# Tile 0's later units loaded through ScalarE's queue, and the preparation of layer 2 begun in the first pair

### What does this kernel compute?

```python
def _attn_ref(q, k, v):            # batch 8, heads 8, sequence 576, head 64
    ...
    scores = scale * np.matmul(q_c, k_c.transpose(0, 1, 2, 4, 3))
    scores = scores - np.max(scores, axis=-1, keepdims=True)
    attn = np.exp(scores)
    attn = attn / (np.sum(attn, axis=-1, keepdims=True) + 1e-09)
    out = np.matmul(attn, v_c)
    ...

def _moe_ref(x, w_gate, w_val, w_out):
    g = x @ w_gate
    silu = g * (1.0 / (1.0 + np.exp(-g)))
    val = x @ w_val
    return (silu * val @ w_out).astype(np.float32)

def _moe2_ref(x, w_gate, w_val, w_out, rms_g):
    rms = np.sqrt(np.mean(x * x, axis=-1, keepdims=True) + 1e-06)
    xn = x / rms * rms_g
    ...                            # the same layer on xn
```

### What does the change do?

Units 5 to 11 are loaded by transfers that ACT issues (`load_unit`) in place of SyncE; unit 4 stays with SyncE. The 12 summed down items of layer 1 come in the first pair as before (four from block 0, two each from blocks 2, 4, 6 and 8); behind each of the last four twos, two items of layer 2 are put in the same period, so that the later periods are 16 in place of 18, and in pair 3 (and 4) they stand at f = 0, 2 and 6. The first pair's sums for items 26 and 27 are done two and three steps earlier. The low split of every item of the last six periods is DVE's. In tile 0's stage GpSimd makes the sums of chunk f + 2 ahead of a low split from f = 8 on. At the tail DVE splits S1 ahead of the first `gather` of the left-over down steps.

```diff
@@ -65,15 +65,20 @@
 up_sums = lambda layer, f: [(layer, "u", f, c, True) for c in range(2)]
 down_sums = lambda layer, *steps: [(layer, "d", s, 0, True) for s in steps]
-PREP = [p for f in range(FC) for p in up_sums(0, f)] + down_sums(0, *range(FC))
+SECOND_LAYER = [(1, kind_, f_, c_, sums_) for f_ in range(FC) for kind_, c_ in (("u", 0), ("u", 1), ("d", 0)) for sums_ in (False, True)]
+PREP = [p for f in range(FC) for p in up_sums(0, f)] + down_sums(0, 0, 1, 2, 3)
+for m_ in range(1, 5):
+    PREP += down_sums(0, 2 * m_ + 2, 2 * m_ + 3) + SECOND_LAYER[2 * m_ - 2:2 * m_]
+PREP += SECOND_LAYER[8:]
 FROM_ODD, ODD_LOADS = 2 * FC, (24, 25)
-for f_ in range(FC):
-    for kind_, c_ in (("u", 0), ("u", 1), ("d", 0)):
-        PREP += [(1, kind_, f_, c_, False), (1, kind_, f_, c_, True)]
 PREP_RING = 4
-PREP_PERIODS = [FC * q + f for q, fs in ((1, range(0, 10, 2)), (2, range(0, 10, 2)), (3, range(0, 10, 2)), (4, (2, 4, 6))) for f in fs]
+PREP_PERIODS = [FC * q + f for q, fs in ((1, range(0, 10, 2)), (2, range(0, 10, 2)), (3, (0, 2, 6)), (4, (0, 2, 6))) for f in fs]
+FROM_PERIODS = len(PREP) - 4 * len(PREP_PERIODS)
+FROM_NORM = len(PREP) - 4 * 6
 
 
 def prep_steps():
@@ -83,21 +88,25 @@
     steps = {}
     for k in range(FROM_ODD, len(PREP)):
         if k in ODD_LOADS:
-            n, e = 0, k - ODD_LOADS[0]
-            at = (None, 3, 5, 6, 7)
-        elif k < 36:
-            m, e = divmod(k - ODD_LOADS[1] - 1, 2)
-            n, at = 2 * m, (2, 7, 8, 9, 11)
+            e = k - ODD_LOADS[0]
+            n, at = 0, (None, 3 + e, 5 + e, 6 + e, 7 + e)
+        elif k < ODD_LOADS[1] + 3:
+            e = k - ODD_LOADS[1] - 1
+            n, at = 0, (2 + e, 5, 7 + e, 8 + e, 10 + e)
+        elif k < FROM_PERIODS:
+            m, nth = divmod(k - ODD_LOADS[1] - 3, 4)
+            n, at = 2 * m + 2, ((1, 5, 7, 8, 10), (2, 7, 8, 9, 11), (2, None, 8, 9, 11), (2, 8, 9, 10, 12))[nth]
         else:
-            (m, nth), e = divmod(k - 36, 4), 0
-            n = PREP_PERIODS[m]
-            at = ((1, None, 6, 8, 10), (1, 5, 7, 9, 11), (2, None, 8, 9, 11), (2, 8, 9, 10, 12))[nth]
-        steps[k] = [None if a is None else 7 * n + a + e for a in at]
+            m, nth = divmod(k - FROM_PERIODS, 4)
+            n, at = PREP_PERIODS[m], ((1, None, 6, 8, 10), (1, 5, 7, 9, 11), (2, None, 8, 9, 11), (2, 8, 9, 10, 12))[nth]
+        steps[k] = [None if a is None else 7 * n + a for a in at]
     return steps
 
 
 PREP_STEPS = prep_steps()
 PREP_LOAD, PREP_SUM, PREP_HI, PREP_LO, PREP_STORE = range(5)
+PREP_LO_ON_DVE = [k % 2 == 0 or k >= FROM_NORM for k in range(len(PREP))]
+PREP_LO_COUNT = [sum(on == PREP_LO_ON_DVE[k] for on in PREP_LO_ON_DVE[:k + 1]) for k in range(len(PREP))]
 PREP_STORED = [32 * (k // PREP_RING + 1) for k in range(len(PREP))]
 PREP_LOADED = [16 * sum(j >= FROM_ODD for j in range(k % PREP_RING, k + 1, PREP_RING)) for k in range(len(PREP))]
 PREP_SUMS = [8 * (k // 2 + 1) if k < FROM_ODD else 4 * sum(p[4] for p in PREP[:k + 1]) for k in range(len(PREP))]
@@ -459,7 +468,7 @@
             def store_prep(k):
                 layer, kind, f, c, sums = PREP[k]
                 b = k % PREP_RING
-                sp.wait_ge(prep_lo_pool if k % 2 else prep_lo_dve, k // 2 + 1)
+                sp.wait_ge(prep_lo_dve if PREP_LO_ON_DVE[k] else prep_lo_pool, PREP_LO_COUNT[k])
                 to = wu_kept[layer, f, :, c, :, :] if kind == "u" else wd_kept[layer, f, :, :, :]
                 for rows, places in SUMS_PUT if sums else BLOCKS_PUT:
                     sp.dma_start(to[:, :, places], prep[:, b, :, rows, :].bitcast(fp32).rearrange("p z r n -> p z (r n)"))\
@@ -517,17 +526,11 @@
             load_v(UNITS)
             load_odd_up(0, 3)
             for f in range(FC):
-                if f == 0:
-                    load_qk(UNITS + 1)
-                    load_v(UNITS + 1)
                 store_odd_up(f)
                 if f == 0:
                     load_down(1)
                 elif f + 3 < FC:
                     load_odd_up(0, f + 3)
-                if f + 2 < 2 * UNITS:
-                    load_qk(UNITS + f + 2)
-                    load_v(UNITS + f + 2)
                 if f == FC - 2:
                     load_up(0)
                 if f % 2:
@@ -1041,7 +1044,7 @@
                     for u in unit_steps(n, i, 5):
                         divide(u)
                     for k in preps(n, i, PREP_LO):
-                        if k % 2 == 0:
+                        if PREP_LO_ON_DVE[k]:
                             split_prep_lo(k)
                     for m, _ in norms(n, i, "low"):
                         sq_low(m)
@@ -1069,10 +1072,11 @@
             for f in range(FC):
                 left = left_steps(2 * f) + left_steps(2 * f + 1) if f < 2 else []
                 for at, (d, j) in enumerate(left[:7]):
+                    if f == 0 and at == 0:
+                        split_h_lo(g, "S1")
                     if j:
                         gather(d, j)
                     if f == 0 and at == 1:
-                        split_h_lo(g, "S1")
                         split_h_lo(g, "S2")
                     if f == 0 and at == 3:
                         split_h_lo(g, "12")
@@ -1253,8 +1257,17 @@
                     act.wait_ge(odd_out_done, KC * layer + dc + 1)
                     act.activation(acc[:, 0, dc, :], odd_out[dc][:, :], ACT.Copy).then_inc(odd_staged, 1)
 
+            def load_unit(u):
+                b, gone = qk_of(u), before(u, qk_of)
+                act.wait_ge(pv_done, gone + 1)
+                act.dma_start(q_bufs[b], q_in[u, :, :]).then_inc(qk_loaded[b], 16)
+                act.dma_start(kp_bufs[b], k_in[u, :, :]).then_inc(qk_loaded[b], 16)
+                act.dma_start(v_bufs[b], v_in[u, :, :]).then_inc(v_loaded[b], 16)
+
             for u, r in FIRST_ACT:
                 (soft_exp, turn, odd_x_high)[r](u)
+                if r == 2 and u < 3:
+                    load_unit(UNITS + 1 + u)
                 if (u, r) in ((2, 0), (1, 1)):
                     split_up_hi(r)
             split_down_hi(0)
@@ -1277,6 +1290,8 @@
                         split_prep_hi(k)
                 if 1 <= f <= 2 * UNITS:
                     keep_x(UNITS + f - 1)
+                if f < UNITS:
+                    load_unit(2 * UNITS + f)
                 if f + 2 < FC:
                     split_up_hi(f + 2)
                 for j in {9: (2,), 11: ODD_X[0]}.get(f, ()):
@@ -1464,10 +1479,12 @@
                     split_prep_lo(1)
                 if f % 2 == 0 and f:
                     split_down_lo(f // 2)
-                if f + 1 < FC:
+                if f + 1 < FC and f < 8:
                     split_prep_lo(2 * f + 3)
                 if f + 2 < FC:
                     sum_odd_up(f + 2)
+                if f + 1 < FC and f >= 8:
+                    split_prep_lo(2 * f + 3)
 
             for n in range(BLOCKS):
                 q, f = divmod(n, FC)
@@ -1491,7 +1508,7 @@
                     for k in preps(n, i, PREP_SUM):
                         sum_prep(k)
                     for k in preps(n, i, PREP_LO):
-                        if k % 2:
+                        if not PREP_LO_ON_DVE[k]:
                             split_prep_lo(k)
                     for step in range(7):
                         for m, half in norms(n, i, "square", step):
```

### What did one profiled run look like?

One profiled execution on the slowest core, in us unless ns is written; L12 is line 12 of the kernel. 1 busy time (PEld: TensorE's weight loads), 2 busy tenths in 40 slices (PEclk: granted clock), 3 DMA queues, 4 the chain that ended last, 5 costly groups with the idle time before them and its releaser, 6 DMA issues.

```text
span 1694.6 us, 26909 instructions
## 1 busy us (share of the span) xinstructions
PE 1665.6 (98%) x9379; PEld 1358.5 (80%) x9379; DVE 1163.5 (69%) x1688; ACT 860.8 (51%) x1435; POOL 865.6 (51%) x770
## 2 busy tenths in 40 slices
PE   7999999999999999999999999999999999999999
PEld 5777788888888888887778888888888888888787
DVE  5766676876778766867796678767875787565611
ACT  5774665566656666544454545444444444434311
POOL 4676545465555455476755773545445544533200
PEclk9999999999999999999999999999999999999999
DMA  8999876699978988698868986765576556655772
GB/s 295 363 319 354 299 256 231 213 371 321 317 237 306 358 305 282 233 380 302 275 230 303 314 281 208 269 218 193 188 265 216 192 186 239 211 192 191 252 230 79
DMA packets 281126, 443.76 MB, mean 262 GB/s; under 512 B 15136, under 2 KB 171808, under 8 KB 279840
## 3 DMA queue, kind: packets, MB, share of 16 engines
q1 hardware_dynamic: 280992, 442.04, 76.4%
HBM read 352.32 MB, written 89.65 MB: 261 GB/s over the span
## 4 chain that ended last, share of the span: by engine, by line
PE 49%; DVE 2%; issue 0%; ACT 0%; DVEq 0%
PE up_b L687 12%; PE up_e L687 8%; PE up_a L687 8%; PE dn_b L718 6%; PE dn_e L718 4%; PE dn_a L718 4%; PE up_e L728 2%; PE up_a L728 2%; PE dn_a L750 0%; PE dn_b L750 0%; PE dn_e L750 0%; PE att L750 0%; DVE acc L957 0%; DVE xraw L972 0%; DVE h_sum L925 0%
## 5 line engine op out<-in xcount | busy, mean ns | idle before, releaser
L687 PE MATMUL up_b<-x_hi,wu 128*128 128x512 f32 x1152 | 402.1, 390 | 0.0
L687 PE MATMUL up_e<-x_hi,wu 128*128 128x512 f32 x768 | 274.9, 399 | 0.0
L687 PE MATMUL up_a<-x_hi,wu 128*128 128x512 f32 x768 | 267.7, 389 | 0.0
L957 DVE TENSOR_TENSOR acc<-dn_b,acc 128x512 f32<-128x512 f32 x256 | 176.0, 688 | 121.4 <-PE dn_b L718 120.8
L687 PEld LDWEIGHTS up_b<-x_hi,wu 128*128 128x128 f32 x1152 | 216.5, 188 | 45.8 <-DVE h_odd L908 0.5
L718 PE MATMUL dn_b<-h_hi,wd 128*128 128x512 f32 x576 | 224.6, 390 | 0.5 <-DVE acc L957 0.4
L687 PE MATMUL up_b<-x_lo,wu 128*128 128x512 f32 x576 | 224.2, 389 | 0.0
L1195 ACT ACTIVATE gate<-up_b 128x512 f32<-128x512 f32 x96 | 57.4, 598 | 312.6 <-PE up_b L687 312.6
L957 DVE TENSOR_TENSOR acc<-dn_e,acc 128x512 f32<-128x512 f32 x176 | 120.9, 687 | 128.8 <-PE dn_e L718 128.3
L687 PEld LDWEIGHTS up_e<-x_hi,wu 128*128 128x128 f32 x768 | 144.6, 188 | 32.1
L687 PEld LDWEIGHTS up_a<-x_hi,wu 128*128 128x128 f32 x768 | 144.2, 188 | 30.1
(11 more groups left out here) (242 smaller groups left out, 3532.9 us busy)
## 6 DMA issues: line engine op xcount, KB each, us to landing
wu<-wu_kept SPq DMA_DIRECT2D x96, 1024.0 KB, 5.7
wu<-wu_kept SPq DMA_DIRECT2D x96, 768.0 KB, 7.2
wd<-wd_kept SPq DMA_DIRECT2D x96, 512.0 KB, 4.8
wd<-wd_kept SPq DMA_DIRECT2D x108, 384.0 KB, 6.6
wu_kept<-prep SPq DMA_DIRECT2D x96, 256.0 KB, 4.9
wd_kept<-prep SPq DMA_DIRECT2D x48, 256.0 KB, 3.8
prep_raw<-wu_in SPq DMA_DIRECT2D x48, 256.0 KB, 7.0
wu_kept<-ow SPq DMA_DIRECT2D x12, 768.0 KB, 5.1
```

The costliest lines, as they stand in the source:

```text
L687: mm = pe.matmul(up_ps[BANK_OF[i]][:, :], wu[:, slot, c, wp, W_AT[i], :], (x_hi, x_lo)[xp][:, i, c, :], start=OPENS[i] and c == 0 and z == ...
L957: dve.tensor_tensor(to, dn_ps[of][:, :], to, ALU.add).then_inc(acc_done, 1)
```

### What were the times without the change?

| | |
|---|---|
| median of 3 runs | 1691.22 us (1689.44 to 1696.3) |
| the profiled execution | 1696.34 us, span 1694.6 us |
| TensorE (PE) busy | 1665.6 us, 98% of the span |
| DVE busy | 1163.5 us, 69% |
| ACT busy | 860.8 us, 51% |
| GpSimd (POOL) busy | 865.6 us, 51% |
| mean rate of all transfers | 262 GB/s |

### What was expected?

TensorE was taken to bound the kernel; 2.5 + 1 + 1.5 + 0.5 + 0.5 - 1 = 5 us won, so 1691.2 - 5 = 1686.2 us, between 1681.0 and 1691.5.

### Faster or slower?

New time over old: 0.9979, so close to no change.

Over 20 runs each the changed kernel takes 1689.64 us (1687.41 to 1692.08), the kernel before 1693.55 us (1689.44 to 1696.3). The ratio is 0.9979, with a 95% interval of 0.9973 to 0.9985: 3.6 us faster, between 2.5 and 4.6. The two profiled executions lie further apart, 1696.34 and 1687.41 us, since the one of before was the slowest of its 20 runs and the one of after the fastest of its own.

What follows compares the result with a forecast made beforehand.

Steps and rivals of the forecast that it cites:

- The bound: Whole kernel: TensorE busy 1665.6 of 1694.6 us, leaving about 29 us idle, plus lowered clock, to win.
- the start of layer 2: From 860 to 870 us: two periods leave that pair, DVE takes over low splits; 0.5 us won.
- The tail: End of the kernel: splitting S1 earlier takes part of 5.1 us of h_lo waits; 0.5 us won.
- 2.5 us of shorter waits: Tile 0's first layer: SyncE's queue freed of unit loads, sums before the last chunks' low split; 2.5 us won.
- 1 us of clock: From 135 to 140 us, clock at 0.79: less TensorE idle time there saves 1 us more.
- The sums ahead of the first products: From 170 to 180 us: two sums come before the first products instead of after; 1.5 us won.
- The cost of the fuller first pair: First pair: eight more items, four of them with sums; 1 us lost.
- The rival: First pair's four fuller periods delay h_lo: up to 15 us lost, 1700 us; slower by over 0.5% given 0.04.

Runs made afterwards that it cites:

- loads alone: The kernel before with only units 5 to 11 loaded by ACT's transfers: 1692.89 us against 1693.77 us, ratio 0.9996.
- changed, loads back: The changed kernel with the unit loads put back to SyncE: 1689.34 us against 1693.77 us of the kernel before, ratio 0.9973.

### Why was the prediction right in direction and wrong in its terms?

**What sets the outcome.** The main cause of the 3.6 us is pair 3, the last pair of layer 1, blocks 36 to 48: it takes 174.0 us where it took 178.8 (from the start of ACT's copy of `up_b` that opens one block to that of another). The preparation had five periods there and now has three, because eight items of layer 2 were put into the first pair. With the new preparation alone, and all else as before, the kernel took 1690.44 us against 1693.77 us, and pair 3 took 173.8 us. In the three kernels profiled with the old preparation pair 3 took 177.7 to 178.8 us, in the five with the new one 173.8 to 174.9 us.

In that pair GpSimd also squares x for the norm and DVE inverts and normalizes. Both therefore came late to the sums of h that open each pair of blocks, and to h_lo, the low part of h, which the matmuls of the down product need. TensorE's waits of the kernel before from 700 to 895 us, and then of the changed one:

```profile
PE dn_e L718 <- DVE h_lo L941: 4.0, 4, 1.9
PE dn_b L718 <- DVE acc L957: 0.4, 1, 0.4
```

```profile
PE up_b L690 <- DVE h_odd L911: 0.9, 1, 0.9
```

The same pair as a window of before and of the changed kernel (stretch, its length, then the busy us of PE, weight loads, DVE, ACT and GpSimd with their instructions, clock, DMA share, GB/s):

```profile
712.00:891.00 179.00, 174.57 (x763) 142.28 (x762) 138.37 (x178) 88.12 (x150) 121.45 (x113) 1.00 0.86 297
```

```profile
707.80:881.80 174.00, 173.12 (x761) 142.43 (x761) 137.54 (x180) 85.00 (x142) 99.91 (x87) 1.00 0.77 269
```

GpSimd has 121.45 - 99.91 = 21.5 us less to do there, and DVE about the same. The longest wait shows how this worked before. GpSimd from 767 us (start, us, line, operation), and DVE behind it:

```profile
767.17 3.00 POOL L1410 TENSOR_TENSOR prep<-prep_raw,prep 128x512 fp32r<-128x512 f32 x2
770.12 1.30 POOL L1434 TENSOR_TENSOR h_lo<-h_even,h_hi 128x512 fp32r<-128x512 f32 x1
771.37 1.30 POOL L1415 TENSOR_TENSOR h_odd<-gate,h_odd 128x512 f32<-128x512 f32 x1
```

```profile
772.70 1.76 DVE L925 TENSOR_TENSOR h_sum<-h_even,h_odd 128x512 f32<-128x512 f32 x1 [3.09 <-POOL h_odd L1415]
...
776.91 1.44 DVE L941 TENSOR_TENSOR h_lo<-h_sum,h_hi 128x512 fp32r<-128x512 f32 x2
```

Two low splits of the preparation, 3.00 us, stood ahead of GpSimd's product; DVE idled 3.09 us for it, and its h_lo, which TensorE was waiting for, came later. In the changed kernel no split stands ahead of GpSimd's h_lo and product, and DVE idles 0.46 us:

```profile
763.08 1.30 POOL L1449 TENSOR_TENSOR h_lo<-h_even,h_hi 128x512 fp32r<-128x512 f32 x1
764.34 1.80 POOL L1430 TENSOR_TENSOR h_odd<-gate,h_odd 128x512 f32<-128x512 f32 x1
```

```profile
766.17 1.77 DVE L928 TENSOR_TENSOR h_sum<-h_even,h_odd 128x512 f32<-128x512 f32 x1 [0.46 <-POOL h_odd L1430]
```

The splits' move to DVE is not needed: with it undone, pair 3 still took 174.2 us. In that kernel the two splits stand ahead of the product again and DVE idles 2.66 us:

```profile
760.75 2.99 POOL L1425 TENSOR_TENSOR prep<-prep_raw,prep 128x512 fp32r<-128x512 f32 x2
```

TensorE's longest wait for h_lo in the pair is 0.6 us there and not 1.9. So at this place the splits are not the whole cause. GpSimd's sums of the preparation, ahead of them in its list, began 13.9 us behind the start of block 38 in that kernel and 15.2 us in the one before, as the transfer they wait for landed sooner. With only GpSimd's order in tile 0's stage changed, and the preparation as before, they began after 14.1 us, the wait was 0.9 us, and pair 3 took 177.7 us. In all eight kernels blocks 38 to 41, in which this place lies, take 44.7 to 46.5 us, and the old and the new preparation overlap in part (45.4 to 46.5 against 44.7 to 45.9 us). The rest of the pair does not depend on it: blocks 41 to 48 take 103.1 to 103.5 us in the three kernels with the old preparation and 100.2 to 100.6 us in the five with the new one. So 3.3 us of the 4.8 are shown to be the preparation's, and of the 1.5 us in blocks 38 to 41 part hangs on when one load lands; why that differs stayed open.

At the end of the pair there is no period at f = 8 any more, and that is the likely cause there, argued from the lists and not tested by itself. DVE of before there, with the normalization and two splits in one heap:

```profile
850.91 0.63 DVE L873 TENSOR_TENSOR prep<-prep_raw,prep 128x512 fp32r<-128x512 f32 x1
851.46 2.56 DVE L966 RECIPROCAL kp<-kp 128x128 f32<-128x128 f32 x3
...
859.11 3.17 DVE L972 SCALAR_TENSOR_TENSOR xraw<-xraw,rms_g,kp 128x512 f32<-128x512 f32 x2
...
867.05 1.47 DVE L941 TENSOR_TENSOR h_lo<-h_sum,h_hi 128x512 fp32r<-128x512 f32 x2
```

DVE of the changed kernel at the same work has the last two normalizing instructions done in 2.04 us in place of 3.17. Behind the start of block 45 (846.9 us before, 839.4 us here) they end after 13.1 us in place of 15.4, and h_lo begins after 18.4 us in place of 20.2; it is 18.4 us also with the splits put back on GpSimd:

```profile
850.43 2.04 DVE L975 SCALAR_TENSOR_TENSOR xraw<-xraw,rms_g,kp 128x512 f32<-128x512 f32 x2
...
857.76 1.47 DVE L944 TENSOR_TENSOR h_lo<-h_sum,h_hi 128x512 fp32r<-128x512 f32 x2
```

**The bound was right.** TensorE is busy 98 to 99% of the span, and the idle time it had left, with what the lowered clock costs, was the most that a change of order could win.

**The term that was mis-sized.** The prediction gave 0.5 us to "the start of layer 2", read from 860 to 870 us. It failed twice. The place was wrong: layer 2 begins with block 48, at 891 us of the span, and not near 855 us as the text ahead of the prediction has it; that window is the end of pair 3. And it priced one wait of four: the h_lo waits between 768 and 868 us come to 4.0 us, and pair 3 was 4.8 us too long. The prediction had the total of the waits for h_lo, 5.1 us, in its rows and booked it under the tail, at 0.5 us. Only 0.7 us of it lay in the tail. Asking when the waits fall would have corrected both.

**The tail.** 0.5 us were forecast for splitting S1, one of the sums of h, earlier. From block 60 on the two traces agree within 0.1 us, so it gave nothing that can be seen: the wait of 0.7 us for h_lo there became two, of 0.8 and 0.2 us.

**Tile 0's stage.** 2.5 us of shorter waits and 1 us of clock were forecast. The waits did shrink: the one ahead of the last chunk's matmuls went from 2.0 us to 0.5 us, only where loads and GpSimd's order were both changed. Whether the time followed is open. The stage ahead of block 0 of before as a window, its row in the columns given above:

```profile
0.00:148.50 148.50, 132.21 (x1245) 103.71 (x1245) 101.21 (x164) 95.79 (x153) 97.19 (x93) 0.97 0.95 327
```

For every kernel profiled, the length of this stage, how long the granted clock was at its lower level (1.2 GHz) in it, and how long TensorE was idle (length less busy time), in us:

| kernel | length | at the lower clock | TensorE idle |
|---|---|---|---|
| before | 148.5 | 10.2 | 16.3 |
| preparation alone | 144.4 | 0 | 17.0 |
| loads alone | 143.4 | 0 | 16.3 |
| GpSimd's order alone | 145.4 | 6.8 | 14.4 |
| changed, loads back | 145.6 | 3.4 | 16.3 |
| changed | 143.4 | 3.4 | 13.8 |
| changed, low splits back | 142.1 | 0 | 14.8 |
| changed, early sums back | 146.3 | 10.2 | 14.6 |

Before and the preparation alone have the same code in this stage, and 4.1 us between them. Length less idle time less half of the time at the lower clock gives 126.6 to 127.9 us in all eight. So 3.4 us of the 5.1 us by which the changed kernel's stage is shorter are clock, and this clock can't be credited to the change: the low stretch from 137.9 to 141.3 us, which was to give 1 us, is missing with the preparation alone too. TensorE is idle 13.8 to 14.8 us in the three kernels with both parts and 16.3 and 17.0 us in the two with neither, which is the size that was forecast; GpSimd's order without ACT's loads has 14.4 us in one kernel and 16.3 us in another, so single traces don't settle it. Nor do the runs show a gain here. With time multiplied by mean granted clock, an estimate of the time at full clock, the changed kernel averages 1686.0 us and before 1689.6 and 1688.5 us in two sets: the 3.9 us that the stages behind block 0 give use that up. The preparation alone stands at 1688.2 us, loads alone at 1688.9 and GpSimd's order alone at 1688.4, with standard errors of 0.3 to 0.5 us.

**The sums ahead of the first products.** 1.5 us were forecast, 0.2 us were lost (two of GpSimd's sums of the preparation moved ahead of the first products; blocks 0 to 12: 185.5 us before, 185.7 us after). GpSimd takes its list in order, so an early sum holds up the products behind it while its load is under way. GpSimd and then ACT of the changed kernel:

```profile
159.07 0.46 POOL L1397 TENSOR_TENSOR prep_raw<-prep_raw 128x128 f32<-128x128 f32 x1 [2.89 <-DMA prep_raw<-wd_in]
...
161.10 2.50 POOL L1430 TENSOR_TENSOR h_even<-gate,h_even 128x512 f32<-128x512 f32 x2
```

```profile
161.18 0.63 ACT L1143 ACTIVATE prep<-prep_raw 128x512 fp32r<-128x512 f32 x1 [2.70 <-POOL prep_raw L1403]
161.71 0.58 ACT L1186 ACTIVATE h_odd<-up_b 128x512 f32<-128x512 f32 x1
```

GpSimd waits 2.89 us for the load, ACT 2.70 us for the sum, and ACT's copy of `up_b`, next in its list, comes late: that is TensorE's new wait of 1.8 us. With the two sums put back that wait was gone and the one of 3.2 us behind it was back.

**The cost of the fuller first pair.** 1 us was forecast. In the changed kernel the four fuller periods (blocks 2 to 10) cost nothing that can be seen: blocks 3 to 11 take the same to 0.1 us in both. 0.6 us are lost in blocks 12 to 14, which take 29.7 us in the three kernels with the old preparation and 30.3 us in the five with the new one. The rival, up to 15 us from h_lo waits in each of those periods, did not occur.

**The sum.** Forecast were 5 us less, and 1686.2 us; measured were 3.6 us less, and 1689.6 us. From block 0 on the stages give 4.8 - 0.2 - 0.6 - 0.1 = 3.9 us. Of the 6 us of gain that were forecast, 5.5 us stood on terms that gave nothing that can be shown (2.5 + 1 + 1.5 us in and just behind tile 0's stage, 0.5 us in the tail), and the term whose place gave 4.8 us had 0.5 us. Seen from the 20 runs of before, 1686.2 us would have been 7.3 us less, where 3.9 us less came out. That the time came out as near as it did is luck: the two errors cancel, and 2.3 us of the distance are those by which the median of before over 20 runs (1693.55 us) lies above that of the three first runs (1691.22 us).

### What carries over to other kernels?

When all engines work in order beside one that is 98% busy, group the bottleneck's waits by their place before pricing a change: four waits of 0.5 to 1.9 us in one stage name the stage that is overfull, and side work taken out of that stage can win them all. Here it mattered more that the work left the stage (3.3 to 4.8 us) than which helper engine did it (0.2 us). When the gain is a few microseconds, set the granted clock of the runs beside their times before crediting a part. An operation moved earlier pays only if its input has landed by then; otherwise everything behind it in that engine's list waits with it.

### What did the runs show of the hardware?

- Runs of one kernel spread with TensorE's granted clock. Of the changed kernel's 20 runs, the 12 with a mean clock of 0.998 average 1689.1 us, and the three with 0.996 average 1692.0 us; 0.002 of 1690 us is 3.4 us. The kernel with the preparation alone ran at 0.9988 on average over 12 runs, the kernel before at 0.9975 over 35, which would be 2.2 us of the 3.3 us between them. So part of a difference of this size can be clock alone. The traces show it too: up to block 0, where both have the same code, before had 10.2 us at the lower level of the clock and the preparation alone none. Why the clock drops less often in some kernels stayed open.
- DVE and GpSimd slow each other here. The median of DVE's low splits of the preparation is 0.685 us in the kernel before, and GpSimd's product at 771.37 us, with DVE idle beside it, took 1.30 us. In this stretch of the changed kernel three such splits take 4.24 us while GpSimd forms two products in 3.45 us; DVE first, then GpSimd:

```profile
754.26 4.24 DVE L876 TENSOR_TENSOR prep<-prep_raw,prep 128x512 fp32r<-128x512 f32 x3
```

```profile
754.51 3.45 POOL L1430 TENSOR_TENSOR h_even<-gate,h_even 128x512 f32<-128x512 f32 x2
```

  The Trainium skill, page "SBUF — State Buffer", section "SBUF: two separate sides", says that a DVE instruction with two SBUF inputs and a GpSimd instruction that reads SBUF exclude each other for the whole instruction. The trace agrees with it, as far as GpSimd's rough spans go: one after another the five would take 3 x 0.685 + 2 x 1.30 = 4.7 us, and together they took 4.24 us, not the 2.6 us of the longer side. It also fits that moving the splits from GpSimd to DVE changed pair 3 by only 0.2 us.
